# Sparse attention, routed experts and an MLP in one kernel: y loaded by feature chunks, the scatter before a weight split, and identity transposes in TensorE's waits

## The chip, the cores and the metric

One core of one Trainium2 chip runs the whole program. The metric is device time in microseconds, median of several executions; 666.22 us before (665.26 to 672.82 in three).

## The reference, cut to what matters

```python
def reference(q, k, v, n_sink, window, moe_..., moe2_...):      # q, k, v: 2 x 8 heads x 768 x 64, float32
    a = softmax(where(is_sink | in_window, q @ k.T / 8, -1e9))  # 4 sinks, window 128
    x = (a @ v) as 1536 tokens x 512
    xn, en = x / (|x| + 1e-6), expert_emb / (|expert_emb| + 1e-6)
    p = softmax(xn @ en.T / tau);  e = argmax(p)                # 8 experts, one for each token
    y[t] = p[t, e] * (relu(x[t] @ w1[e]) @ w2[e])               # 512 -> 1024 -> 512
    h = y @ w_in                                                # 512 -> 2048
    return maximum(0.01 * h, h) @ w_out                         # 2048 -> 512
```

## The kernel before

Attention runs in 48 units of two heads and 128 queries; the routing of the first batch of 768 tokens is hidden in it, that of the second follows it. The routing makes, by small matmuls, a list of token numbers for each expert (`ids`), a table of blocks for each expert, and the slot of each block (`slot_of`). Then blocks of up to 128 tokens pass through the experts: GpSimd gathers a block by an indirect DMA, TensorE transposes it and multiplies in three products of split operands (high and low parts), and GpSimd scatters the result to `y_tokens`. While one expert runs, the weights of the next are split into high and low parts in 16 chunks by ScalarE, VectorE and GpSimd (GpSimd takes chunks 1, 5, 9 and 13); the MLP's weights follow in the same way. The MLP takes 512 tokens at a time: `y_in` is loaded, transposed, split, and 16 hidden tiles of 128 features are made and consumed in turn. It can't begin before the last scatter has landed, as any token may be in the last block.

Of the kernel before, what the change touches and what calls it, by code (L numbers as in the profile page):

```python
# [14 lines left out]
P = 128  # L15
# [34 lines left out]
def attn_moe_mlp(nc, qT, kT, v, vT, n_sink, window, emb, tau, w1, w2, w_in, w_out, out):  # L50
# [3 lines left out]
    with ctx:  # L54
# [175 lines left out]

        y_in_done = [sem(f"y_in_done{t}") for t in range(TB // P)]
        ytr_done, yhi_done, ylo_done = sem("ytr_done"), sem("yhi_done"), sem("ylo_done")
# [43 lines left out]
        def _(sp):  # L276
# [90 lines left out]
            def load_y(tb):  # L367
                for t in range(TB // P):
                    src = y_tokens[bass.ds(tb * TB + t * P, P), :]
                    sp.dma_start(y_in[:, t, :], src).then_inc(y_in_done[t], 16)  # L370

# [17 lines left out]
        def _(pool):  # L389
# [148 lines left out]
            with pool.Fori(0, E, 2) as e0:  # L538
                for par in range(2):
                    e = e0 + par  # L540
                    nxt_hi, nxt_lo = ((hiB, loB), (hiA, loA))[par]
                    blocks = pool.value_load(itab[0:1, bass.ds(e, 1)], min_val=1, max_val=N // P)
                    base = pool.value_load(itab[0:1, bass.ds(e + E, 1)], min_val=0, max_val=MAXB - 1)
                    with pool.Fori(0, blocks) as bl:
                        k = base + bl

                        def next_weights(chunks):

                            with pool.If(bl == 0):
                                for j in chunks:  # L550
                                    pool.wait_ge(whi_done, e * 16 + j + 1)
                                    at = slice(j * WCH, (j + 1) * WCH)
                                    pool.tensor_tensor(nxt_lo[:, at], raw[:, at], nxt_hi[:, at].bitcast(F32),
                                                       ALU.subtract).then_inc(split_done[j // 4], 1)

                        next_weights((1, 5))
                        gather_block(k + 2)
                        next_weights((9, 13))
                        scatter_block(k)


        @block.scalar
        def _(act):
# [103 lines left out]
            with act.Fori(0, E, 2) as e0:  # L667
                for par in range(2):
# [4 lines left out]
                    with act.Fori(0, blocks) as bl:  # L673
                        k = base + bl

                        def next_weights(chunks):

                            with act.If(bl == 0):
                                for j in chunks:
                                    if j == 0:  # L680
                                        act.wait_ge(y_done, k + AHEAD)
                                    if j % 4 == 0:
# [20 lines left out]
                                       ACT.Copy).then_inc(hhi_done, 1)  # L703
                        next_weights(range(6, 16))
                        act.wait_ge(y_done, k + 1 + AHEAD)
                        act.wait_ge(y_stored, k * 16 + DMA_AHEAD)
                        act.activation(y_sb[:, :], y_ps[:, :], ACT.Copy).then_inc(yev_done, 1)


# [3 lines left out]

            def y_high(tb):
                for t in range(TB // P):
                    act.wait_ge(ytr_done, tb * 4 + t + 1)
                    act.wait_ge(g_done, tb * CF2 + AHEAD)
                    act.activation(yT_hi[:, :, t * P:(t + 1) * P],
                                   yT_ps[t % 2][:, :].rearrange("p (c t) -> p c t", c=CD), ACT.Copy).then_inc(yhi_done, 1)

            y_high(0)
            with act.Fori(0, N // TB) as tb:
                for f in range(CF2):
                    with act.If(tb == 0):
                        if f % 4 == 0:
                            act.wait_ge(raw_in[f // 4], 16 * (E + 1))
                        high(f, hiB, None)
                    act.wait_ge(g_done, tb * CF2 + f + 1 + AHEAD)
                    act.wait_ge(glo_done, tb * CF2 + max(f - 1, 0) + AHEAD)
                    act.activation(g_sb[f % 2][:, :], g_ps[f % 2][:, :], ACT.Copy, scale=0.01).then_inc(small_done, 1)  # L730
                    act.wait_ge(leaky_done, tb * CF2 + f + 1)
                    act.wait_ge(o_done, tb * CF2 + max(f - 1, 0) + AHEAD)
                    act.activation(gT_hi[f % 2][:, :], g_sb[f % 2][:, :], ACT.Copy).then_inc(ghi_done, 1)  # L733
                with act.If(tb < N // TB - 1):
                    y_high(tb + 1)
                act.wait_ge(stored, tb * 64 + DMA_AHEAD)
                act.wait_ge(gates_here, tb + 1)
                for t in (0, 2):
                    act.wait_ge(out_done, tb * 3 + t + 1)
                    act.activation(o_sb[:, t, :], out_ps[t][:, :], ACT.Copy, scale=gate_c[:, t:t + 1]).then_inc(o_act, 1)  # L740


        @block.tensor
        def _(pe):
# [105 lines left out]

            def listed(tiles, first_, last_, placed_before=None):

                for i in range(tiles.start, tiles.stop):
                    if placed_before is not None:
                        pe.wait_ge(placed_done, placed_before + i - tiles.start + 1)
                    mm = pe.matmul(list_ps, in_place[:, i, :], in_row[:, i, :],
                                   start=(first_ and i == tiles.start), stop=(last_ and i == tiles.stop - 1))
                return mm
# [7 lines left out]
            def first_list():  # L866

                pe.wait_ge(placed_done, 2 * QT)
                listed(ALL, True, True).then_inc(rows_done, 1)

            def second_batch():

                pe.wait_ge(oh_done, 2)
                ranks_seen(rank_ps)
                ranks(rank_ps, EARLY, True).then_inc(rank_done, 1)
                ranks_seen(late_ps)
                for j in range(EARLY.stop):
                    pe.matmul(late_ps.rearrange("p (i e) -> p i e", e=E)[:, EARLY.stop:, :], ones[:, :],
                              onehot_b[:, j:j + 1, :].to_broadcast([P, QT + 1 - EARLY.stop, E]), start=False, stop=False)
                pe.wait_ge(oh_done, 3)  # L880
                ranks(late_ps, LATE, True).then_inc(rank_done, 1)
                listed(EARLY, True, False, 2 * QT + EARLY.stop)
                listed(LATE, False, True, 2 * QT + QT + EARLY.stop).then_inc(rows_done, 1)

# [141 lines left out]

            def y_transposed(tb):
                for t in range(TB // P):
                    pe.wait_ge(y_in_done[t], tb * 16 + 16)
                    pe.wait_ge(ylo_done, tb * 4 + max(t - 1, 0) + AHEAD)  # L1030
                    for c in range(CD):
                        mm = pe.transpose(yT_ps[t % 2][:, c * P:(c + 1) * P], y_in[:, t, c * P:(c + 1) * P], ident[:, :])  # L1032
                    mm.then_inc(ytr_done, 1)

            def mlp_hidden(tb, f):

                pe.wait_ge(glo_done, tb * CF2 + max(f - 1, 0) + AHEAD)
                for c in range(CD):
                    at = slice(c * F2 + f * P, c * F2 + (f + 1) * P)
                    mm = three(g_ps[f % 2][:, :], hiA[:, at], loA[:, at], yT_hi[:, c, :], yT_lo[:, c, :],  # L1040
# [14 lines left out]

            for piece in range(4):
                pe.wait_ge(split_done[piece], 4 * E + AHEAD)
            total = pe.value_load(itab[0:1, 2 * E:2 * E + 1], min_val=E, max_val=MAXB)
            pe.wait_ge(yev_done, total + 1)
            pe.wait_ge(xlo_done, total + 1)  # L1060
            y_transposed(0)
            with pe.Fori(0, N // TB) as tb:
                pe.wait_ge(ylo_done, tb * 4 + 4 + AHEAD)
                mlp_hidden(tb, 0)
                pe.wait_ge(o_act, tb * 2 + AHEAD)
                pe.wait_ge(o_dve, tb * 2 + AHEAD)
                for f in range(CF2):
                    if f < CF2 - 1:
                        mlp_hidden(tb, f + 1)
                    else:  # L1070
                        with pe.If(tb < N // TB - 1):
                            y_transposed(tb + 1)
                    mlp_out(tb, f)
# [3 lines left out]
        def _(dve):  # L1077
# [249 lines left out]
            def second_batch(last_group):  # L1327
# [35 lines left out]
                dve.drain().then_inc(table_done, 1)  # L1363
                for step in range(5):
                    slots_of_blocks(step)
                    dve.drain()
                dve.drain().then_inc(slots_done, 1)

# [141 lines left out]

            x_low(0)
            for g in (GROUPS - 2, GROUPS - 1):
                squares(xc[:, g % XR, :, :], g % 3, HP - 1)
# [28 lines left out]

            def y_low(tb):
                for t in range(TB // P):
                    dve.wait_ge(yhi_done, tb * 4 + t + 1)
                    tok = slice(t * P, (t + 1) * P)
                    dve.tensor_tensor(yT_lo[:, :, tok], yT_ps[t % 2][:, :].rearrange("p (c t) -> p c t", c=CD),  # L1547
                                      yT_hi[:, :, tok].bitcast(F32), ALU.subtract).then_inc(ylo_done, 1)

            y_low(0)  # L1550
            with dve.Fori(0, N // TB) as tb:
# [11 lines left out]
                with dve.If(tb < N // TB - 1):  # L1563
                    y_low(tb + 1)
                dve.wait_ge(stored, tb * 64 + DMA_AHEAD)
# [3 lines left out]
                dve.wait_ge(o_done, tb * CF2 + CF2 + AHEAD)  # L1569
                dve.tensor_scalar(o_sb[:, 3, :], out_ps[3][:, :], gate_c[:, 3:4], None, ALU.mult).then_inc(o_dve, 1)  # L1570


# [36 lines left out]
```

## Time and profile before

| | before |
|---|---|
| median of 3 | 666.22 us |
| profiled execution | 666.97 us, span 665.3 us |
| PE busy | 609.7 us (92%) |
| DVE busy | 312.8 us (47%) |
| ACT busy | 286.9 us (43%) |
| POOL busy | 144.9 us (22%) |

The span in 40 slices of 16.6 us; a digit is the busy share of an engine in tenths, and PEclk is TensorE's granted clock in tenths of full speed (9 is 90% or more):

```profile
PE   1999988975899999999999479999999999999997
DVE  3566677675782174568263633333432222422222
ACT  1566656650872274577274433333322222422222
POOL 4011122122562264476354500000000000000000
PEclk9999999995999999999999869999999999999999
```

The two dips of PE are the seams: the routing of the second batch (slices 9 and 10, 145 to 175 us) and the entry into the MLP (slices 23 and 24, 375 to 395 us). The chain of work that ended last gives PE 69% of the span, issue 9%, DVE 7%, the queue of POOL 5%.

### The profile page before, as it was taken

What the parts mean: (1) busy time and instruction counts of PE and PEld (TensorE: products, weight loads), DVE (VectorE), ACT (ScalarE), POOL (GpSimd) and SP (SyncE); (2) the same over time, 40 slices, a digit from 0 to 9 for tenths busy, and PEclk for the clock granted to TensorE, in tenths of its full rate; (3) what the DMA queues carried; (4) which work ended last, traced back from release to release, by engine and by line L of the source; (5) the groups of instructions that cost most, each with busy time, mean ns of one, the idle gap of its engine ahead of it and who ended that gap; (6) DMA issues with size and microseconds to landing.
All of it is one profiled execution on the core that took longest, in us unless ns stands there. A gap on an engine that the chain in (4) does not pass through costs nothing.

```text
span 665.3 us, 10594 instructions
## 1 busy us (share of the span) xinstructions
PE 609.7 (92%) x3094; PEld 489.8 (74%) x3095; DVE 312.8 (47%) x810; ACT 286.9 (43%) x591; POOL 144.9 (22%) x233
## 2 busy tenths in 40 slices
PE   1999988975899999999999479999999999999997
PEld 1877766754788877877878358888788888788886
DVE  3566677675782174568263633333432222422222
ACT  1566656650872274577274433333322222422222
POOL 4011122122562264476354500000000000000000
PEclk9999999995999999999999869999999999999999
DMA  6166645533493163849345380000030000100001
GB/s 250 61 222 234 225 143 193 187 97 97 144 330 125 47 221 121 273 177 337 116 164 183 96 315 1 0 1 0 1 126 0 0 0 0 63 0 0 0 0 63
DMA packets 33505, 76.77 MB, mean 115 GB/s; under 512 B 2936, under 2 KB 9080, under 8 KB 32960
## 3 DMA queue, kind: packets, MB, share of 16 engines
q1 hardware_dynamic: 30384, 66.32, 28.6%
q0 software_dynamic: 2800, 9.18, 4.2%
q10 hardware_dynamic: 288, 0.88, 0.4%
q8 instruction: 15, 0.25, 0.1%
q14 instruction: 18, 0.15, 0.1%
HBM read 65.36 MB, written 11.01 MB: 115 GB/s over the span
## 4 chain that ended last, share of the span: by engine, by line
PE 69%; issue 9%; DVE 7%; POOLq 5%; POOL 3%; ACT 2%; DVEq 2%; DMA 2%; SPq 0%; ACTq 0%
PE bank L974 18%; PE bank L975 17%; PE bank L976 17%; PE bank L783 4%; PE bank L796 3%; PE bank L764 2%; PE bank L823 2%; PE bank L824 2%; POOLq L526 1%; DVE p_sb L1161 1%; POOL x_blk L503 1%; PE bank L998 1%; DMA tau_f<-in_tau 1%; PE bank L1032 1%; PE bank L833 1%
## 5 line engine op out<-in xcount | busy, mean ns | idle before, releaser
L1559 DVE TENSOR_TENSOR g_sb<-g_sb,bank 128x512 f32<-128x512 f32 x48 | 33.0, 688 | 145.3 <-ACT g_sb L730 145.3
L730 ACT ACTIVATE g_sb<-bank 128x512 f32<-128x512 f32 x48 | 28.7, 598 | 151.4 <-PE bank L976 151.2
L974 PE MATMUL bank<-yT_hi,hiA 128*128 128x512 f32 x192 | 75.6, 394 | 1.5 <-DVE yT_lo L1547 1.5
L974 PE MATMUL bank<-hiB,gT_hi 128*128 128x512 f32 x192 | 75.4, 393 | 0.6 <-DVE gT_lo L1561 0.5
L975 PE MATMUL bank<-yT_lo,hiA 128*128 128x512 f32 x192 | 75.4, 393 | 0.0
L976 PE MATMUL bank<-yT_hi,loA 128*128 128x512 f32 x192 | 75.2, 392 | 0.0
L975 PE MATMUL bank<-loB,gT_hi 128*128 128x512 f32 x192 | 74.8, 390 | 0.0
L976 PE MATMUL bank<-hiB,gT_lo 128*128 128x512 f32 x192 | 74.8, 390 | 0.0
L1499 DVE TENSOR_TENSOR loB<-raw,hiB 128x512 fp32r<-128x512 f32 x64 | 54.3, 885 | 24.2 <-ACT hiB L660 23.9
L1499 DVE TENSOR_TENSOR loA<-raw,hiA 128x512 fp32r<-128x512 f32 x48 | 43.9, 962 | 15.7 <-ACT hiA L660 15.4
L1161 DVE CUSTOM_DVE_ANT_0 p_sb<-bank,mask 128x288 f32<-128x288 f32 (+1 forms) x96 | 37.5, 428 | 27.6 <-PE bank L783 24.0
L592 ACT ACTIVATE p_sb<-p_sb,nmax 128x288 f32<-128x288 f32 (+1 forms) x96 | 43.9, 507 | 14.1 <-DVE nmax L1161 13.5
L1561 DVE TENSOR_TENSOR gT_lo<-g_sb,gT_hi 128x512 fp32r<-128x512 f32 x48 | 33.2, 692 | 33.5 <-ACT gT_hi L733 33.5
L604 ACT ACTIVATE pT<-bank 128x256 f32<-128x256 f32 (+1 forms) x96 | 33.3, 386 | 31.4 <-PE bank L796 31.0
L660 ACT ACTIVATE hiB<-raw 128x512 fp32r<-128x512 f32 x80 | 44.8, 620 | 4.6 <-issue 4.6
L783 PE MATMUL bank<-k_sb,q_sb 64*128 64x288 f32 (+1 forms) x192 | 35.1, 443 | 12.1 <-issue 12.1
L733 ACT ACTIVATE gT_hi<-g_sb 128x512 fp32r<-128x512 f32 x48 | 30.3, 632 | 36.2 <-DVE g_sb L1559 36.2
L974 PEld LDWEIGHTS bank<-yT_hi,hiA 128*128 128x128 f32 x192 | 36.4, 190 | 9.5 <-issue 1.9
L974 PEld LDWEIGHTS bank<-hiB,gT_hi 128*128 128x128 f32 x192 | 36.1, 188 | 9.5 <-DVE gT_lo L1561 2.3
L976 PEld LDWEIGHTS bank<-yT_hi,loA 128*128 128x128 f32 x192 | 36.5, 190 | 7.7
L975 PEld LDWEIGHTS bank<-yT_lo,hiA 128*128 128x128 f32 x192 | 36.5, 190 | 7.5
L976 PEld LDWEIGHTS bank<-hiB,gT_lo 128*128 128x128 f32 x192 | 36.0, 188 | 7.6
(211 smaller groups left out, 1220.2 us busy)
## 6 DMA issues: line engine op xcount, KB each, us to landing
raw<-in_w SPq DMA_DIRECT2D x32, 1024.0 KB, 6.4
v_flat<-in_v SPq DMA_DIRECT2D x8, 584.0 KB, 7.3
raw<-in_w_in SPq DMA_DIRECT2D x4, 1024.0 KB, 5.0
raw<-in_w_out SPq DMA_DIRECT2D x4, 1024.0 KB, 8.2
vT_sb<-in_vT SPq DMA_DIRECT2D x8, 448.0 KB, 6.0
k_sb<-in_kT SPq DMA_DIRECT2D x7, 480.0 KB, 4.5
x_tokens<-xc SPq DMA_DIRECT2D x24, 128.0 KB, 1.9
y_in<-y_tokens SPq DMA_DIRECT2D x12, 256.0 KB, 4.0
```

The lines of the kernel that those rows point to most:

```text
L592: act.activation(p, p, ACT.Exp, bias=nmax[:, 2 * (u % 2) + h:2 * (u % 2) + h + 1], scale=-1.0).then_inc(exp_done, 1)
L604: act.activation(pT[2 * (u % 2) + h][:, at], pT_ps[h][:, at], ACT.Copy).then_inc(pT_done, 1)
L660: act.activation(hi_w[:, j * WCH:(j + 1) * WCH], raw[:, j * WCH:(j + 1) * WCH], ACT.Copy).then_inc(whi_done, 1)
L733: act.activation(gT_hi[f % 2][:, :], g_sb[f % 2][:, :], ACT.Copy).then_inc(ghi_done, 1)
L783: pe.matmul(s_ps[2 * (u % 2) + h][:, 0:w], q_sb[n % 2][rows, i * P:(i + 1) * P], k_sb[n % 2][rows, c:c + w], start=True, stop=True).then_i ...
L974: pe.matmul(ps, lhs_hi, rhs_hi, start=first_, stop=False)
L975: pe.matmul(ps, lhs_hi, rhs_lo, start=False, stop=False)
L976: return pe.matmul(ps, lhs_lo, rhs_hi, start=False, stop=last_)
L1161: dve.tensor_tensor_reduce(p_sb[:, g % 2, at, 0:w], s_ps[at][:, 0:w], m[:, 0:w], -SCALE, 3.0e38, ALU.add, ALU.min, nmax[:, at:at + 1]).the ...
L1499: dve.tensor_tensor(lo_w[:, at], raw[:, at], hi_w[:, at].bitcast(F32), ALU.subtract).then_inc(signal, 1)
L1559: dve.tensor_tensor(g_sb[f % 2][:, :], g_sb[f % 2][:, :], g_ps[f % 2][:, :], ALU.max).then_inc(leaky_done, 1)
L1561: dve.tensor_tensor(gT_lo[f % 2][:, :], g_sb[f % 2][:, :], gT_hi[f % 2][:, :].bitcast(F32), ALU.subtract).then_inc(glo_done, 1)
```

## The change

- `y_in` of a token block is loaded in four DMAs of 128 features each (512 tokens, pieces of 512 bytes) in place of four of 128 tokens. Transposes, high and low parts go by feature chunk. Chunks 2 and 3 are transposed between the products of the first hidden tile, and each chunk's products wait for that chunk alone. For the later token blocks, chunks 2 and 3 are evicted after the outputs of the block before.
- GpSimd scatters a block before it splits weight chunk 13; ScalarE evicts the block's result before it makes the high parts of chunks 12 to 15.
- VectorE makes the slot table (`slots_of_blocks`, five steps) after the low part of the first gathered block, in place of before it.
- TensorE makes identity transposes (`keep_busy`) that nothing reads: 6 + 22 + 8 + (four times 2 and once 4) + 28 in the second batch's routing, 58 behind the last expert.

```diff
@@ SyncE, load_y
-                for t in range(TB // P):
-                    src = y_tokens[bass.ds(tb * TB + t * P, P), :]
-                    sp.dma_start(y_in[:, t, :], src).then_inc(y_in_done[t], 16)
+                for c in range(CD):
+                    src = y_tokens[bass.ds(tb * TB, TB), c * P:(c + 1) * P].rearrange("(t p) d -> p t d", p=P)
+                    sp.dma_start(y_in[:, :, c * P:(c + 1) * P], src).then_inc(y_in_done[c], 16)
@@ GpSimd, end of a block
-                        next_weights((9, 13))
+                        next_weights((9,))
                         scatter_block(k)
+                        next_weights((13,))
@@ ScalarE, end of a block
-                        next_weights(range(6, 16))
+                        next_weights(range(6, 12))
                         act.wait_ge(y_done, k + 1 + AHEAD)
                         act.wait_ge(y_stored, k * 16 + DMA_AHEAD)
                         act.activation(y_sb[:, :], y_ps[:, :], ACT.Copy).then_inc(yev_done, 1)
+                        next_weights(range(12, 16))
@@ ScalarE, MLP
-                    y_high(tb + 1)
+                    y_high(tb + 1, (0, 1))
...
                     act.activation(o_sb[:, t, :], out_ps[t][:, :], ACT.Copy, scale=gate_c[:, t:t + 1]).then_inc(o_act, 1)
+                with act.If(tb < N // TB - 1):
+                    y_high(tb + 1, (2, 3))
@@ TensorE, routing
+            def keep_busy(records, ps):
+                for _ in range(records):
+                    pe.transpose(ps[:, 0:P], ident[:, :], ident[:, :])
...
             def second_batch():
+                keep_busy(6, pT_ps[0])
                 pe.wait_ge(oh_done, 2)
...
+                keep_busy(22, pT_ps[0])
                 pe.wait_ge(oh_done, 3)
                 ranks(late_ps, LATE, True).then_inc(rank_done, 1)
-                listed(EARLY, True, False, 2 * QT + EARLY.stop)
-                listed(LATE, False, True, 2 * QT + QT + EARLY.stop).then_inc(rows_done, 1)
+                keep_busy(8, pT_ps[0])
+                for i in range(QT):
+                    if i > 0:
+                        keep_busy(4 if i == LATE.start else 2, pT_ps[0])
+                    pe.wait_ge(placed_done, 2 * QT + EARLY.stop + i + 1 + (LATE.stop - LATE.start) * (i >= LATE.start))
+                    mm = pe.matmul(list_ps, in_place[:, i, :], in_row[:, i, :], start=(i == 0), stop=(i == QT - 1))
+                mm.then_inc(rows_done, 1)
+                keep_busy(28, pT_ps[0])
@@ TensorE, MLP
+            def y_transposed(tb, chunks):
+                for c in chunks:
+                    pe.wait_ge(y_in_done[c], tb * 16 + 16)
+                    pe.wait_ge(ylo_done, tb * CD + max(c - 1, 0) + AHEAD)
+                    for t in range(TB // P):
+                        mm = pe.transpose(yT_ps[c % 2][:, t * P:(t + 1) * P], y_in[:, t, c * P:(c + 1) * P], ident[:, :])
                     mm.then_inc(ytr_done, 1)
...
                 for c in range(CD):
+                    if f == 0:
+                        pe.wait_ge(ylo_done, tb * CD + c + 1 + AHEAD)
+                        if c < 2:
+                            y_transposed(tb, (c + 2,))
...
+            keep_busy(58, bank[6])
             total = pe.value_load(itab[0:1, 2 * E:2 * E + 1], min_val=E, max_val=MAXB)
             pe.wait_ge(yev_done, total + 1)
             pe.wait_ge(xlo_done, total + 1)
-            y_transposed(0)
+            y_transposed(0, (0, 1))
...
@@ VectorE, routing
                 dve.drain().then_inc(table_done, 1)
-                for step in range(5):
-                    slots_of_blocks(step)
-                    dve.drain()
-                dve.drain().then_inc(slots_done, 1)
...
             x_low(0)
+            for step in range(5):
+                slots_of_blocks(step)
+                dve.drain()
+            dve.drain().then_inc(slots_done, 1)
             for g in (GROUPS - 2, GROUPS - 1):
                 squares(xc[:, g % XR, :, :], g % 3, HP - 1)
```

## Rows read from the trace of the kernel before

**Rows 1.** Chain of waits, MLP's entry: start us, length us, what.

```profile
372.26 1.51 POOL loA L553
...
378.67 2.75 DMA y_tokens<-y_sb,dcopy
381.44 2.78 DMA y_in<-y_tokens
...
390.61 0.79 PE bank L974
```

**Rows 2.** Windows: PE, PEld, DVE, ACT, POOL busy, PEclk, DMA share, GB/s.

```profile
390.00:395.00 5.00, 4.39 (x12) 3.55 (x13) 1.07 (x2) 0.27 (x1) 0.00 (x0) 0.59 1.03 388
```

**Rows 3.** Timeline after the routing: start us, us, engine, line, operation, idle before.

```profile
156.69 0.39 DVE L1283 TENSOR_TENSOR later<-number,kbase 128x224 f32<-128x224 f32 x1 [0.17 <-issue]
...
161.99 0.99 POOL L503 DMA_INDIRECT x_blk<-x_tokens,gcopy  x1 [0.79 <-issue]
...
169.10 0.58 ACT L689 ACTIVATE h_sb<-bank 128x512 f32<-128x512 f32 x1
```

More of the change, by code:

```diff
@@ L229, in attn_moe_mlp @@
         y_done, yev_done, y_stored = sem("y_done"), sem("yev_done"), sem("y_stored")
-        y_in_done = [sem(f"y_in_done{t}") for t in range(TB // P)]
+        y_in_done = [sem(f"y_in_done{c}") for c in range(CD)]
         ytr_done, yhi_done, ylo_done = sem("ytr_done"), sem("yhi_done"), sem("ylo_done")
@@ L712, in _, with y_high @@
             act.wait_ge(y_stored, total * 16 + DMA_AHEAD)
-            def y_high(tb):
-                for t in range(TB // P):
-                    act.wait_ge(ytr_done, tb * 4 + t + 1)
+            def y_high(tb, chunks):
+                for c in chunks:
+                    act.wait_ge(ytr_done, tb * CD + c + 1)
                     act.wait_ge(g_done, tb * CF2 + AHEAD)
-                    act.activation(yT_hi[:, :, t * P:(t + 1) * P],
-                                   yT_ps[t % 2][:, :].rearrange("p (c t) -> p c t", c=CD), ACT.Copy).then_inc(yhi_done, 1)
-            y_high(0)
+                    act.activation(yT_hi[:, c, :], yT_ps[c % 2][:, :], ACT.Copy).then_inc(yhi_done, 1)
+            y_high(0, range(CD))
             with act.Fori(0, N // TB) as tb:
@@ L849, in ranks_seen, with listed @@
                           seen_b[:, :].unsqueeze(1).to_broadcast([P, QT + 1, E]), start=True, stop=False)
-            def listed(tiles, first_, last_, placed_before=None):
+            def listed(tiles, first_, last_):
                 for i in range(tiles.start, tiles.stop):
-                    if placed_before is not None:
-                        pe.wait_ge(placed_done, placed_before + i - tiles.start + 1)
                     mm = pe.matmul(list_ps, in_place[:, i, :], in_row[:, i, :],
@@ L1024, in _ @@
                         mm.then_inc(y_done, 1)
[L1027 to L1032, printed above, removed]
+            def y_transposed(tb, chunks):
+                for c in chunks:
+                    pe.wait_ge(y_in_done[c], tb * 16 + 16)
+                    pe.wait_ge(ylo_done, tb * CD + max(c - 1, 0) + AHEAD)
+                    for t in range(TB // P):
+                        mm = pe.transpose(yT_ps[c % 2][:, t * P:(t + 1) * P], y_in[:, t, c * P:(c + 1) * P], ident[:, :])
                     mm.then_inc(ytr_done, 1)
@@ L1054, in mlp_out @@
                 mm.then_inc(o_done, 1)
-            for piece in range(4):
-                pe.wait_ge(split_done[piece], 4 * E + AHEAD)
+            keep_busy(58, bank[6])
             total = pe.value_load(itab[0:1, 2 * E:2 * E + 1], min_val=E, max_val=MAXB)
@@ L1060, in _ @@
             pe.wait_ge(xlo_done, total + 1)
-            y_transposed(0)
+            y_transposed(0, (0, 1))
+            for piece in range(4):
+                pe.wait_ge(split_done[piece], 4 * E + AHEAD)
             with pe.Fori(0, N // TB) as tb:
-                pe.wait_ge(ylo_done, tb * 4 + 4 + AHEAD)
                 mlp_hidden(tb, 0)
@@ L1071, in _ @@
                         with pe.If(tb < N // TB - 1):
-                            y_transposed(tb + 1)
+                            y_transposed(tb + 1, (0, 1))
                     mlp_out(tb, f)
@@ L1541, in _, with y_low @@
             dve.wait_ge(gathered, total * 16 + 32)
[L1543 to L1550, printed above, removed]
+            def y_low(tb, chunks):
+                for c in chunks:
+                    dve.wait_ge(yhi_done, tb * CD + c + 1)
+                    dve.tensor_tensor(yT_lo[:, c, :], yT_ps[c % 2][:, :], yT_hi[:, c, :].bitcast(F32),
+                                      ALU.subtract).then_inc(ylo_done, 1)
+            y_low(0, range(CD))
             with dve.Fori(0, N // TB) as tb:
@@ L1563, in _ @@
                 with dve.If(tb < N // TB - 1):
-                    y_low(tb + 1)
+                    y_low(tb + 1, (0, 1))
                 dve.wait_ge(stored, tb * 64 + DMA_AHEAD)
@@ L1570, in _ @@
                 dve.tensor_scalar(o_sb[:, 3, :], out_ps[3][:, :], gate_c[:, 3:4], None, ALU.mult).then_inc(o_dve, 1)
+                with dve.If(tb < N // TB - 1):
+                    y_low(tb + 1, (2, 3))
 _NAMES = ["qT", "kT", "v", "vT", "n_sink", "window", "emb", "tau", "w1", "w2", "w_in", "w_out"]
```

## Prediction

> The change acts at two seams around the experts. TensorE is the limit inside the experts and inside the MLP; at the seams it waits, and what ends its waits is a chain through the other engines.
>
> Into the MLP that chain is GpSimd, the last scatter, the load of y, then transposes and evictions [rows 1]. A split like the one that now comes after the scatter took 1.51 us, so the scatter should start about 1.4 us sooner. From the landing of y (384.22) to the first MLP product (390.61) pass 6.4 us, all four token tiles; with one feature chunk first, the remaining chunks follow behind the products, which I put at 3.5 us of gain. The load in 512-byte pieces gives back perhaps 0.7. The first products ran at a granted clock of 0.59 [rows 2]; fillers end before y lands, so I count only half of some 1.6 us. Sum at this seam: about 5 us.
>
> In the routing the fillers should keep the clock up, but the products that get faster then wait for ScalarE: the first hidden eviction starts at 169.10, after the exponentials of the gates, and these wait for the norms, which GpSimd takes up only after the second gather (161.99) [rows 3]. The slot table, 1.9 us from 156.69, used idle time of VectorE; behind the first low part it delays that gather, the norms and the eviction. I expect 1 to 3 us lost there, 1.5 in the sum, and half a microsecond at the two later token blocks, where two of four chunks are now evicted after the outputs.
>
> Net: 666.2 - 5 + 2 = 663.2 us. The strongest way to the other side: the delayed slot table costs 4 us or more in the routing and TensorE, idle again, falls to the low clock, while fine-grained loads eat the gain at the MLP: 668.5 us. I predict 663.2 us, range 656.5 to 668; faster by over 2% 0.06, within 2% 0.9, slower by over 2% 0.04.

## The result, and the profile after

The kernel became slower.

| | before | after |
|---|---|---|
| median | 668.31 us (20 runs) | 674.05 us (20 runs) |
| ratio to before, 95% interval | | 1.0085 [1.0065, 1.0105] |
| profiled execution | 666.97 us, span 665.3 us | 674.64 us, span 672.8 us |
| PE busy | 609.7 us | 623.5 us |
| DVE busy | 312.8 us | 321.5 us |
| POOL busy | 144.9 us | 139.2 us |

The page of after, 40 slices of 16.8 us:

```profile
PE   2999878997679999997999989999999999999997
DVE  3466577675575146648618464333342222422222
ACT  1566556760654245747527543333232222422222
POOL 4011121220453234537425330000000000000000
PEclk9999999998889999999999999999999999999999
```

The clock digits look better than before. But TensorE has new holes, counted from slice 0: slice 11 (7, from 185 us), and slice 18 (7, from 303 us) in the middle of the experts, where before had nines.

To place the time, the trace is cut at events that both kernels have. The first cut is the start of the last attention product, because attention's own length, which the change doesn't touch, varies from profile to profile (that product starts at 145.10 us in before and 148.70 in after; the six experiments lie between 145.62 and 148.68). "Eviction" is ScalarE's write of a block's result, `y_sb`; there are 16 blocks, and the first, the tenth and the last are the only block of their expert. The end of a profile is known to 0.1 us, so the last stretch and the sum are good to about that.

| stretch, us | before | after | difference |
|---|---|---|---|
| last attention product to the first expert's first second-layer product | 28.97 | 31.54 | +2.57 |
| from there to the 1st eviction | 7.12 | 7.97 | +0.85 |
| 1st to 2nd eviction | 12.84 | 17.97 | +5.13 |
| 10th to 11th eviction | 13.09 | 16.34 | +3.25 |
| the other blocks together | 168.07 | 168.28 | +0.21 |
| last eviction to the MLP's first output product | 22.94 | 17.08 | -5.86 |
| from there to the end | 267.17 | 264.92 | -2.25 |
| sum | 520.20 | 524.10 | +3.90 |

So the MLP gave 8.1 us, and the experts and the seam ahead of them took 12.0. The rest of the 7.5 us between these two profiles is attention's 3.6.

The MLP's entry in after, as the chain of waits shows it (start us, length us, what), against [rows 1]:

```profile
392.50 2.79 DMA y_tokens<-y_sb,dcopy
395.28 3.94 issue
...
400.85 0.63 PE bank L1046 x4
401.48 0.23 PE bank L988
```

The last scatter starts 1.70 us after the last eviction does (at 390.80); before it was 3.48 us (375.19 to 378.67). Products come at 0.23 us instead of 0.43, and the clock window that answers to [rows 2] is full (columns as there):

```profile
400.00:405.00 5.00, 4.12 (x21) 3.23 (x22) 3.19 (x5) 2.11 (x4) 0.00 (x0) 1.00 0.98 337
```

The first expert's block in after, as a timeline, against [rows 3]:

```profile
165.39 0.38 DVE L1301 TENSOR_TENSOR later<-number,kbase 128x224 f32<-128x224 f32 x1
...
168.44 0.19 POOL L516 TENSOR_TENSOR carry<-zero_i 128x1 int32<-128x1 int32 x1 [8.25 <-DVEq L1529]
...
170.03 0.99 POOL L503 DMA_INDIRECT x_blk<-x_tokens,gcopy  x1 [0.79 <-issue]
...
171.05 1.37 POOL L445 TENSOR_TENSOR rn<-ss,half 128x6 f32<-128x6 f32 x1
...
175.27 0.58 ACT L690 ACTIVATE h_sb<-bank 128x512 f32<-128x512 f32 x1
...
175.90 0.66 PE L1012 MATMUL bank<-ident,h_sb 128*128 128x128 f32 x4 [3.32 <-ACT h_sb L690]
```

The slot table now starts behind the low part of the first block, and what ends GpSimd's 8.25 us of idleness is the drain behind the table. The second gather, the norms, the gates and the first hidden eviction follow in a row, and TensorE waits 3.32 us for that eviction.

The new hole around 316 us, as a timeline (the tenth block has just ended, the eleventh is the first of the next expert):

```profile
311.96 4.13 DVE L1513 TENSOR_TENSOR loB<-raw,hiB 128x512 fp32r<-128x512 f32 x2 [0.35 <-ACT hiB L661]
312.52 1.31 POOL L553 TENSOR_TENSOR loB<-raw,hiB 128x512 fp32r<-128x512 f32 x1
314.04 1.50 POOL L553 TENSOR_TENSOR loA<-raw,hiA 128x512 fp32r<-128x512 f32 x1 [0.21 <-ACT hiA L661]
...
316.02 2.95 DVE L1513 TENSOR_TENSOR loA<-raw,hiA 128x512 fp32r<-128x512 f32 x3
316.60 1.81 POOL L553 TENSOR_TENSOR loA<-raw,hiA 128x512 fp32r<-128x512 f32 x1 [1.06 <-ACT hiA L661]
318.89 0.68 DVE L1522 TENSOR_TENSOR hT_lo<-bank,hT_hi 128x512 fp32r<-128x512 f32 x1
...
319.71 0.47 PE L988 MATMUL bank<-hiB,hT_hi 128*128 128x512 f32 x1 [3.57 <-DVE hT_lo L1522]
```

Read it from the last line up. TensorE waits 3.57 us for the low part of the hidden block. VectorE makes that after five weight splits, two of the old expert (chunks 14 and 15) and three of the new. A split takes it 0.68 us alone; the first two took 4.13 us together (2.43 and 1.78), while GpSimd ran chunk 13, moved behind the scatter, and then the next expert's chunk 1; the last of the five took 1.75 us beside GpSimd's chunk 5.

### The profile page after: what moved, and what is told of

It reads as the page before. It is cut to its first block, busy times and chain, and to the rows that moved or that the text cites. A ratio compares the mean times of both kernels' runs of the same rounds, so it can differ in the third digit from the quotient of the medians.

```text
span 672.8 us, 10917 instructions
## 1 busy us (share of the span) xinstructions
PE 623.5 (93%) x3228; PEld 502.1 (75%) x3229; DVE 321.5 (48%) x810; ACT 287.0 (43%) x591; POOL 139.2 (21%) x233
## 4 chain that ended last, share of the span: by engine, by line
PE 51%; issue 22%; POOLq 9%; DMA 6%; DVE 5%; POOL 5%; DVEq 1%; ACT 1%; SPq 0%; ACTq 0%
PE bank L988 13%; PE bank L990 12%; PE bank L989 12%; DMA v_flat<-in_v 4%; PE bank L786 3%; PE bank L799 2%; POOLq L526 2%; POOLq L517 2%; POOL x_blk L503 2%; PE bank L826 2%; PE bank L827 2%; PE bank L767 1%; POOL loA L553 1%; POOL loB L553 1%; POOLq L514 1%
## 5 line engine op out<-in xcount | busy, mean ns | idle before, releaser
L1513 DVE TENSOR_TENSOR loB<-raw,hiB 128x512 fp32r<-128x512 f32 x64 | 60.4, 969 | 30.1 <-ACT hiB L661 29.6
L1513 DVE TENSOR_TENSOR loA<-raw,hiA 128x512 fp32r<-128x512 f32 x48 | 46.6, 1007 | 20.0 <-ACT hiA L661 19.6
L988 PE MATMUL bank<-hiB,hT_hi 128*128 128x512 f32 x80 | 33.9, 423 | 8.7 <-DVE hT_lo L1522 8.7
```

The source lines that it names most:

```text
L988: pe.matmul(ps, lhs_hi, rhs_hi, start=first_, stop=False)
L1513: dve.tensor_tensor(lo_w[:, at], raw[:, at], hi_w[:, at].bitcast(F32), ALU.subtract).then_inc(signal, 1)
```

## The experiments

All but one start from the changed kernel. Ratios are to the kernel before, timed on the same chip; the stretches are cut as above.

| us | changed | order back | table back | both back | ScalarE's order back | chunk 13 on VectorE | both back, no transposes |
|---|---|---|---|---|---|---|---|
| ratio | 1.0085 | 0.9976 | 1.0016 | 0.9906 | 1.0034 | 0.9970 | 0.9952 |
| attention to first second-layer product | 31.54 | 31.55 | 28.43 | 28.71 | 31.36 | 31.56 | 28.85 |
| to 1st eviction | 7.97 | 7.11 | 6.41 | 7.11 | 7.12 | 6.99 | 7.11 |
| 1st to 2nd eviction | 17.97 | 12.86 | 17.94 | 12.84 | 16.37 | 14.50 | 12.85 |
| 10th to 11th eviction | 16.34 | 12.93 | 16.36 | 13.42 | 16.36 | 14.50 | 13.09 |
| last eviction to first output product | 17.08 | 20.99 | 16.95 | 21.22 | 19.52 | 17.06 | 21.04 |
| from there to the end | 264.92 | 265.01 | 264.95 | 264.99 | 264.95 | 265.01 | 264.95 |
| last attention product to the end | 524.10 | 517.54 | 519.00 | 515.16 | 524.98 | 517.61 | 515.42 |

### The order of the weight splits put back

```diff
 # ScalarE
-                        next_weights(range(6, 12))
+                        next_weights(range(6, 16))
...
-                        next_weights(range(12, 16))
 # GpSimd
-                        next_weights((9,))
+                        next_weights((9, 13))
                         scatter_block(k)
-                        next_weights((13,))
```

> The changed kernel with the order of the weight splits put back alone (ScalarE makes chunks 6 to 15 before it evicts the block's result, GpSimd splits chunk 13 before the scatter). Theory: the late splits cost the two blocks that follow a one-block expert some 5.1 and 3.3 us (the time between evictions there rose from 12.84 to 17.97 and from 13.09 to 16.34), so this run is 5 to 8 us faster than the changed kernel (ratio to the kernel before 0.997 to 1.001) and both intervals are back below 14 us; the wait ahead of the last scatter gives back about 1.4 us. Rival: the loss comes from the slot table alone and the second block only inherits it; then the time stays within 2 us of the changed kernel (ratio 1.006 to 1.011).

Measured: 667.2 us, ratio 0.9976 [0.9953, 0.9998]. Both long intervals are gone (12.86 and 12.93 us), and the MLP's entry is 3.9 us longer, since the scatter is late again. The theory holds; the rival falls.

### The slot table put back

```diff
                 dve.drain().then_inc(table_done, 1)
+                for step in range(5):
+                    slots_of_blocks(step)
+                    dve.drain()
+                dve.drain().then_inc(slots_done, 1)
...
             x_low(0)
-            for step in range(5):
-                slots_of_blocks(step)
-                dve.drain()
-            dve.drain().then_inc(slots_done, 1)
```

> The changed kernel with the slot table put back ahead of the first gathered block's low part, alone. Theory: the late table holds back the second gather, the norms, the gates and with them the first eviction, and costs the first block about 4 us; so this run is 3 to 5 us faster than the changed kernel (ratio to the kernel before 1.001 to 1.004). Rival: the chain to the first eviction is ended by GpSimd and ScalarE whatever VectorE does, and the loss lies in the weight splits; then it is within 1 us of the changed kernel (ratio 1.007 to 1.010).

Measured: 669.79 us, ratio 1.0016 [0.9982, 1.0049]. The way from attention to the first second-layer product falls from 31.54 to 28.43 us and the next stretch from 7.97 to 6.41; the two long intervals stay at 17.94 and 16.36. So the losses are separate: this one is the table's, and the long intervals aren't inherited from it.

### Both put back

The two edits above together.

> The changed kernel with both the order of the weight splits and the slot table put back; what stays of the change is the MLP's entry by feature chunks and the identity transposes. Theory: all of the loss is in those two parts and what stays gains some 6 to 8 us at the MLP; ratio to the kernel before 0.987 to 0.992. Rival: the identity transposes cost time of their own on the way through the routing; then the ratio stays above 0.995.

Measured: 663.44 us, ratio 0.9906 [0.9877, 0.9936]. What is left of the change, the entry by chunks with the identity transposes, makes the kernel faster than before. The whole loss lies in the two parts taken out.

### ScalarE's order put back alone

The ScalarE half of the first edit; GpSimd still splits chunk 13 behind the scatter.

> The changed kernel with ScalarE's order put back alone; GpSimd still splits chunk 13 after the scatter. Theory a: the loss behind one-block experts comes from ScalarE's late chunks 12 to 15, whose low parts VectorE then has to make ahead of the next block's hidden low part; with them early nearly all of it is gone (ratio 0.996 to 1.001, the interval behind a one-block expert under 14 us). Theory b: GpSimd's late chunk 13 is enough, because VectorE's splits take over 3 us while GpSimd works through two of its own in a row; then at least half of the loss stays (ratio 1.003 or more, an interval of over 15 us).

Measured: 672.14 us, ratio 1.0034 [1.0008, 1.006]; intervals of 16.37 and 16.36 us. Theory b: ScalarE's late chunks aren't needed for most of the loss, GpSimd's one late chunk is enough; the first interval is 1.6 us shorter than in the changed kernel, the second the same. The ratio fell by more than the profiles show (1.0085 to 1.0034, while from the last attention product to the end it is 524.98 us against 524.10), and that isn't explained. The timeline behind the first block in this kernel:

```profile
187.00 1.30 POOL L553 TENSOR_TENSOR loB<-raw,hiB 128x512 fp32r<-128x512 f32 x1
...
187.78 4.00 DVE L1512 TENSOR_TENSOR loA<-raw,hiA 128x512 fp32r<-128x512 f32 x2 [0.91 <-ACT hiA L661]
...
188.25 1.30 POOL L553 TENSOR_TENSOR loA<-raw,hiA 128x512 fp32r<-128x512 f32 x1
...
189.87 1.36 POOL L553 TENSOR_TENSOR loA<-raw,hiA 128x512 fp32r<-128x512 f32 x1 [0.32 <-ACT hiA L661]
...
191.70 0.68 DVE L1521 TENSOR_TENSOR hT_lo<-bank,hT_hi 128x512 fp32r<-128x512 f32 x1
```

and the same place in the kernel with both put back, where GpSimd was busy with the scatter and splits nothing until VectorE is through:

```profile
186.41 1.03 POOL L509 DMA_INDIRECT y_tokens<-y_sb,dcopy  x1 [0.86 <-issue]
186.54 1.29 DVE L1515 TENSOR_TENSOR loA<-raw,hiA 128x512 fp32r<-128x512 f32 x2 [0.45 <-ACT hiA L660]
...
187.75 0.68 DVE L1524 TENSOR_TENSOR hT_lo<-bank,hT_hi 128x512 fp32r<-128x512 f32 x1
187.97 2.98 POOL L553 TENSOR_TENSOR loA<-raw,hiA 128x512 fp32r<-128x512 f32 x2 [0.52 <-issue]
```

The same two splits by VectorE: 4.00 us beside GpSimd's, 1.29 us without.

### Chunk 13 on VectorE

```diff
 # GpSimd
                         scatter_block(k)
-                        next_weights((13,))
 # VectorE
-                                    if j % 4 != 1:
+                                    if j % 4 != 1 or j == 13:
                                         low(j, *nxt, e * 16 + j + 1, split_done[j // 4])
```

> The changed kernel with weight chunk 13 split by VectorE in place of GpSimd; the scatter stays early, ScalarE's chunks 12 to 15 stay late, the slot table stays late. VectorE has 0.69 us more to do for each expert. Theory: what stretches VectorE behind a one-block expert is GpSimd working at the same time (a split on VectorE takes 0.68 us alone and 1.75 to 2.47 us beside GpSimd's); without the late split on GpSimd most of the two long intervals (17.97 and 16.34 us) goes, both come under 15 us, and the kernel is 3 to 7 us faster than the changed one (ratio to the kernel before 0.998 to 1.004). Rival: lateness itself is what costs, whoever makes the split, so that VectorE with one split more is later still: intervals of 16 us and more, ratio 1.007 or higher.

Measured: 665.9 us, ratio 0.997 [0.9946, 0.9995]; both intervals 14.50 us. The sooner scatter, ScalarE's late chunks and the late table are all still there, and VectorE has one split more for each expert. Its timeline:

```profile
189.72 2.25 DVE L1512 TENSOR_TENSOR loA<-raw,hiA 128x512 fp32r<-128x512 f32 x3 [1.42 <-ACT hiA L660]
191.48 1.62 POOL L553 TENSOR_TENSOR loA<-raw,hiA 128x512 fp32r<-128x512 f32 x1 [1.26 <-ACT hiA L660]
191.90 0.68 DVE L1521 TENSOR_TENSOR hT_lo<-bank,hT_hi 128x512 fp32r<-128x512 f32 x1
...
192.72 0.48 PE L987 MATMUL bank<-hiB,hT_hi 128*128 128x512 f32 x1 [1.71 <-DVE hT_lo L1521]
```

TensorE's wait is 1.71 us here. The rival, that lateness costs whoever makes the split, falls for the larger part: 3.5 of 5.1 us and 1.8 of 3.3 are gone. The 1.4 to 1.7 us by which 14.50 is above the old intervals are what lateness may still cost.

### Both put back, and no identity transposes

This kernel leaves out every `keep_busy` as well.

> The kernel with both the order of the weight splits and the slot table put back, and without any identity transposes: what stays of the change is the MLP's entry by feature chunks. Theory: the transposes in the routing move nothing of the chain (the granted clock fell before the first expert's products all the same), those ahead of the MLP keep the clock up for its first products and transposes and are worth 2 to 3 us; so this run is 1.5 to 3.5 us slower than the kernel with the transposes (ratio to the kernel before 0.993 to 0.997), with a clock of about half ahead of the MLP's first products. Rival: the gain is all in the chunks, and the time stays within 1 us (ratio 0.989 to 0.992).

Measured: 664.29 us, ratio 0.9952 [0.9923, 0.9982], against 0.9906 [0.9877, 0.9936] with the transposes. By the ratios the theory fits, by the profiles the rival: from the last attention product to the end they differ by 0.26 us only (515.42 and 515.16), and the entry, where 2 to 3 us were expected, took 21.04 us without the transposes and 21.22 with them. The intervals overlap and the two were timed on different chips, so nothing firm follows on the time; the trace says why the transposes do little in this form. The windows without them, columns as in the rows ahead of the prediction:

```profile
155.00:160.00 5.00, 3.54 (x12) 2.93 (x12) 3.79 (x22) 0.00 (x0) 0.64 (x1) 0.50 0.35 117
...
165.00:170.00 5.00, 3.87 (x10) 3.11 (x11) 2.74 (x8) 0.00 (x0) 2.35 (x2) 0.55 0.21 57
...
390.00:395.00 5.00, 4.66 (x16) 3.96 (x17) 2.26 (x5) 1.83 (x4) 0.00 (x0) 0.52 1.04 376
```

and with them:

```profile
155.00:160.00 5.00, 4.91 (x43) 4.46 (x41) 3.92 (x19) 0.00 (x0) 1.09 (x1) 1.00 0.16 44
...
165.00:170.00 5.00, 5.00 (x17) 3.89 (x15) 1.60 (x6) 1.53 (x11) 1.46 (x2) 0.66 0.18 52
...
390.00:395.00 5.00, 5.00 (x18) 4.13 (x17) 1.44 (x3) 1.68 (x3) 0.00 (x0) 0.63 1.04 395
```

They hold the clock where TensorE has nothing to do (155 to 160: 1.00 against 0.50), and it is down all the same when the real products come (0.66 and 0.63), after TensorE has stood idle in between (3.9 us ahead of the first transposes of y).

## Why the prediction was wrong

The forecast was 663.2 us, 3 us faster than the 666.2 then measured for before; the kernel came out 5.7 us slower (674.05 against 668.31 us, ratio 1.0085).

**The main cause, which the forecast had no term for.** Moving one of GpSimd's splits of the next expert's weights (chunk 13) behind the scatter of a block's result was counted only as 1.4 us saved at the last scatter, and as free everywhere else. It isn't free behind an expert that has one block. There the moved split and GpSimd's next one follow each other, just while VectorE has its own splits of the next expert to make ahead of the low part that TensorE's second layer waits for. VectorE's splits, 0.68 us alone, took 1.75 to 2.47 us beside GpSimd's, and TensorE stood still for 3.6 us. There are two such places (the third one-block expert is the last, with the MLP behind it), and the time between block results rose there from 12.84 to 17.97 and from 13.09 to 16.34 us: 8.4 us.

With the order of the splits put back alone, both fell to 12.9 us and the kernel to 667.2 us (ratio 0.9976). With ScalarE's half of the order put back and GpSimd's split left late they were still 16.4 us, and with only the moved split given to VectorE, scatter still early, they fell to 14.5 us and the kernel to 665.9 us (0.997). So GpSimd's split beside VectorE's makes 5.3 us (what went when VectorE took the split) to 6.8 us (what stayed with ScalarE's order put back) of the 8.4; the rest, for which the later work of the other engines and the lower clock are candidates, wasn't separated.

What the old order had was a pause: GpSimd was busy issuing the scatter, and VectorE made its splits for the next block undisturbed (two in 1.29 us, against 4.00 us with GpSimd's split behind the scatter). The "sooner scatter" used that pause up. In the first of the two places TensorE's clock fell as well: the granted clock was 1.00 from 190 to 195 us and 0.83 from 195 to 200, and 1.00 at the second place, from 310 to 320.

**The slot table: right mechanism, too small.** The forecast took 1.5 us for it, with 1 to 3 as the bounds: the table, done behind the first block's low part, holds back the second gather, the norms, the gates and the first hidden eviction. The trace shows that chain link by link, and the first hidden eviction started 9.55 us after the first hidden product instead of 6.42. Up to the first expert's second-layer product it cost 2.6 us, to the block's end 3.4. With the table put back alone these two stretches fell from 39.5 to 34.8 us, so 4.7 us in this kernel, three times the term. What the bounds left out is that TensorE, idle for 3.3 us until that eviction and for 1.85 us more ahead of the second layer, then ran its first second-layer products (from 180.24 us) at a lower clock; before, theirs (from 174.07 us) had 1.00 from 175 to 180. The window in after (PE, PEld, DVE, ACT, POOL busy, then the clock, 0.66):

```profile
180.00:185.00 5.00, 4.76 (x16) 3.89 (x17) 4.27 (x7) 3.15 (x7) 2.83 (x5) 0.66 0.72 249
```

The forecast named this as the way to the other side, at 4 us or more, but left it out of its range: 668.5 us against an upper end of 668.

**The MLP's entry: the sum right, its terms not.** The forecast was 5 us: 1.4 for the sooner scatter, 3.5 for beginning with one feature chunk, less 0.7 for loading in 512-byte pieces, and 0.8 for the clock, half of 1.6. From the last block's result to the first output product it took 17.08 us instead of 22.94, 5.9 less.

- The scatter gave 1.8 us (it started 3.48 us behind the last block's result before, 1.70 after).
- The chunks gave less than put. With the old split order and slot table and no identity transposes, only the load and transposes by chunks being new, the entry took 21.04 us: 1.9 us gained where 3.5 less 0.7 was put. The pieces hardly show in the first of the four loads, which TensorE waits for: with the split order and the slot table put back, it landed 2.87 us after the scatter, against 2.78 before. The last of the four landed 6.1 us after it, against 5.2.
- The clock, then, went with the remaining 2.2 us, an estimate from these numbers, where 0.8 was put. It stayed full through the entry (1.00 from 400 to 405 us, against 0.59 from 390 to 395 before), for a reason the forecast didn't see: the sooner scatter and the 58 transposes together leave TensorE idle for only 1.5 us. With the transposes but the scatter late again it was 3.9 us, the clock fell (0.63), and the entry took 21.2 us. With ScalarE's order put back and the scatter 1.8 us behind the result it was 2.1 us, the clock still fell (0.53 from 395 to 400 us), and the entry took 19.5 us.

So part of the scatter's worth is the clock, and that the four terms added up to nearly the measured gain is in part luck. What the sooner scatter does without the transposes wasn't tried.

**The later token blocks: wrong sign.** Half a microsecond was put down as lost, because two chunks are evicted after the outputs; about 2.2 us were gained. From the MLP's first output product to the end every kernel with the chunks took 264.9 to 265.0 us, before 267.17. The old transposes waited for a low part of y at both changes of block, as this line of the waits of before shows, from 400 us to the end (engine and line, what it waited for, us in total, times, longest):

```profile
PE bank L1032 <- DVE yT_lo L1547: 2.1, 2, 1.1
```

With both losing parts put back and the chunks kept, the same view has no line at all. That fits the order: two of four chunks are transposed ahead, and the other two come between the products.

**The routing's transposes: right that they save nothing there, but by another way.** The forecast had the clock up and the gain lost to ScalarE. The clock was up to 160 us (1.00, then 0.92 to 165) and down when the first product came at 165.72 (0.50 in the window from 165 to 170), after TensorE had waited for the first gather and for the low part. With the split order and the slot table put back, the time from the last attention product to the end was 515.4 us without any identity transposes and 515.2 with them.

Summed: -5.9 and -2.25 at the MLP, +3.4 at the seam, +8.4 behind the one-block experts, +0.2 elsewhere: 3.9 us slower in the two profiles, 5.7 us slower in the medians. What makes up the difference between 3.9 and 5.7 isn't settled; attention's length, which no part of the change touches, moves by 3.6 us between profiles.

## What to carry to other kernels

When a piece of work is moved to make something start sooner, ask what it will now run beside, in every iteration and not only in the last, for which it was moved: here a split moved behind the last scatter saved 1.8 us once, and in two other places the same move cost 5.3 to 6.8 us. A wait on one engine can be the pause that another engine lives on. Filler work in a wait is no gain by itself: with 3.9 us of idleness behind it the clock was down when the real work came, and the entry took as long with it as without (21.2 and 21.0 us). Here the wait behind the filler had to be shortened too.

## What the hardware showed that was not expected

A subtraction of two operands in SBUF on VectorE (128x512, 0.68 us alone) doesn't share with one on GpSimd; one of the two waits. Where VectorE's is the one, it ended 0.55 to 0.56 us after GpSimd's, to name four: at 314.39 after 313.83 and 316.09 after 315.54 in the changed kernel, 190.11 after 189.55 and 191.78 after 191.23 with ScalarE's order put back. In the latter kernel one VectorE split overlapped two of GpSimd's in a row and took 2.33 us (187.78 to 190.11). The first two in the changed kernel, one by one:

```profile
311.96 2.43 DVE L1513 TENSOR_TENSOR loB<-raw,hiB 128x512 fp32r<-128x512 f32 x1 [0.35 <-ACT hiB L661]
314.31 1.78 DVE L1513 TENSOR_TENSOR loB<-raw,hiB 128x512 fp32r<-128x512 f32 x1
```

The Trainium skill's page "SBUF — State Buffer", section "Who interferes with whom", states that a VectorE instruction with two SBUF inputs contends with a GpSimd instruction that reads SBUF, and that the one that comes second is blocked until the other is done. The ends 0.55 us apart agree with the blocking. That the first to start is left alone the changed kernel's trace bears out in part. Twelve VectorE splits that began ahead of a GpSimd split they met kept 0.68 to 0.69 us. But the one that began while GpSimd was still issuing the scatter, 0.56 to 0.60 us ahead of the late chunk 13, was the one stretched, to 2.42 to 2.47 us, for each of the eight experts: the one at 311.96 began ahead of GpSimd's at 312.52 (GpSimd's spans are rough). A VectorE split beside a scatter's issue with no split right behind it took 0.69 us (at 272.47 us). Why the late chunk wins isn't shown. It does so for every expert, and only behind the two one-block experts does TensorE stand still for 3.6 us.
